# Weight pieces 7 and 8 and a first tap move to chunk 3 of the first phase

### What is the reference?

```python
# x: (2, 4096, 192); weight: (8, 7); w_in: (192, 2048); w_out: (2048, 192)
w = softmax(weight, axis=-1)
x = einsum('hk,bskhg->bshg', w, seven_last_tokens(x))      # 8 heads of 24 channels
x = x.reshape(8192, 192)

h = x @ w1_in                                              # layer 1
g = where(h >= 1, h, where(h <= -1, 0, (h + 1)**2 / 4))
x = g @ w1_out

r = maximum(x @ w2_in, 0)                                  # layer 2
return (s * (r * r) + b) @ w2_out
```

### What was edited?

In the first phase ScalarE rounds pieces 7 and 8 and multiplies block 1's first tap after the square of chunk 3 and ahead of the rounding of chunk 2, and no longer before the relu of chunk 4. VectorE scales the taps at the end of chunk 2's turn, works on piece 7 in chunk 3's turn between second(2) and low(2), keeps piece 8 before chunk 4's g, and does the second tap (m(0, 1)) behind chunk 4's g. At chunk 6 it does piece 9 ahead of three taps and not behind them. VectorE's phase gets the argument `between`, which ScalarE's phase had.

```diff
 # ScalarE
             phase(0, None, 0, 0, blk=0, extras=e,
-                  between={1: [w(5), w(6)]},
-                  early={4: [w(7), w(8), lambda: tap0(0)], 6: [w(9), w(10)], 8: [w(11), lambda: tap0(1)],
+                  between={1: [w(5), w(6)], 3: [w(7), w(8), lambda: tap0(0)]},
+                  early={6: [w(9), w(10)], 8: [w(11), lambda: tap0(1)],
                          10: [lambda: round_mixed_rem(1, X1, None)], 14: [lambda: round_mixed(1, X1, None)]})
 # VectorE, phase()
                     if j == 3 and layer == 0 and opening(blk):
                         second(S0 + 2, 0)
+                    for f in (between or {}).get(j, ()):
+                        f()
                     if j % 2:
                         low(layer, S0 + j - 1, 0, (x_hi[1], x_lo[1]) if ends and j == CH - 1 else None)
 # VectorE, the first phase
             e = {1: [w(3)],
-                 4: [scale_taps, w(7), w(8), m(0, 1)],
-                 6: [m(0, 2), m(0, 3), m(0, 4), w(9)],
+                 4: [w(8)],
+                 6: [w(9), m(0, 2), m(0, 3), m(0, 4)],
                  8: [w(10), m(0, 5), m(0, 6), m(1, 1)],
 ...
-            phase(0, None, 0, 0, blk=0, early=e, extras={2: [w(5), w(6)]})
+            phase(0, None, 0, 0, blk=0, early=e, between={3: [w(7)]},
+                  extras={2: [w(5), w(6), scale_taps], 4: [m(0, 1)]})
```

More of the change, by code:

```diff
@@ L697, in weights_lo, with phase @@
                                             ALU.subtract).then_inc((w1_lo_done, w2_lo_done)[layer], 1)
-            def phase(layer, before, S0, P0, blk=None, blk_before=None, early=None, extras=None, ends=False):
+            def phase(layer, before, S0, P0, blk=None, blk_before=None, early=None, between=None, extras=None, ends=False):
                 for j in range(CH):
```

### Where does the old version spend its time?

How to read it: one execution, slowest core, us unless ns; L and a number is a source line. 1 busy time by engine, 2 the same in 40 slices (tenths; PEclk the granted TensorE clock), 3 DMA queues, 4 the chain that set the end, 5 groups by cost and what they waited for, 6 DMA issues and landing times.

```text
span 1125.3 us, 22857 instructions
## 1 busy us (share of the span) xinstructions
PE 1117.8 (99%) x9728; PEld 917.3 (82%) x9728; DVE 858.7 (76%) x778; ACT 692.0 (61%) x691; POOL 3.4 (0%) x16
## 2 busy tenths in 40 slices
PE   9999999999999999999999999999999999999998
PEld 5788888888888888888888888888888888888886
DVE  8998888677787877877788677787777877666665
ACT  6877765576555756556655666556655566665544
POOL 1000000000000000000000000000000000000000
PEclk9999999999999999999999999999999999999999
DMA  5121100000000000000000100001000000000000
GB/s 159 29 67 52 44 1 1 30 29 1 1 1 29 29 1 1 1 29 29 1 1 1 39 20 1 1 10 49 1 1 1 1 29 1 1 1 1 29 1 29
DMA packets 13044, 21.30 MB, mean 19 GB/s; under 512 B 1184, under 2 KB 5792, under 8 KB 12960
## 3 DMA queue, kind: packets, MB, share of 16 engines
q1 hardware_dynamic: 12800, 19.86, 6.0%
q10 hardware_dynamic: 96, 0.13, 0.0%
q0 software_dynamic: 64, 0.00, 0.0%
HBM read 13.70 MB, written 6.29 MB: 18 GB/s over the span
## 4 chain that ended last, share of the span: by engine, by line
PE 97%; DVE 1%; ACT 1%; issue 0%; DMA 0%; SPq 0%; ACTq 0%
PE acc L940 30%; PE h L834 30%; PE acc_rem L951 20%; PE h L847 15%; PE acc L1095 1%; DVE g L581 0%; ACT r L357 0%; DVE g L561 0%; DVE g L569 0%; DMA xraw_rem<-in_x 0%; PE acc L980 0%; DVE g_lo L593 0%; ACT shared L547 0%; ACT r L365 0%; ACT g_hi L379 0%
## 5 line engine op out<-in xcount | busy, mean ns | idle before, releaser
L572 DVE SCALAR_TENSOR_TENSOR g<-r,scale,h 128x1024 f32<-128x1024 f32 x128 | 161.9, 1278 | 94.2 <-ACT r L360 94.2
L381 ACT ACTIVATE g_hi<-g,shift 128x1024 fp32r<-128x1024 f32 x127 | 146.4, 1153 | 114.2 <-PE acc_rem L951 104.9
L357 ACT ACTIVATE r<-h,half 128x1024 f32<-128x1024 f32 x126 | 136.0, 1113 | 113.9 <-PE h L847 113.7
L360 ACT ACTIVATE r<-h 128x1024 f32<-128x1024 f32 x128 | 127.4, 1025 | 127.0 <-PE h L847 123.5
L940 PE MATMUL acc<-g_hi,dn_lo 64*128 64x512 f32 x1012 | 197.1, 386 | 0.0
L951 PE MATMUL acc_rem<-g_hi,dn_rem 64*128 64x512 f32 x1012 | 197.1, 386 | 0.0
L951 PE MATMUL acc_rem<-g_lo,dn_rem 64*128 64x512 f32 x1012 | 197.1, 386 | 0.0
L940 PE MATMUL acc<-g_lo,dn_hi 64*128 64x512 f32 x1012 | 197.1, 386 | 0.0
L940 PE MATMUL acc<-g_hi,dn_hi 64*128 64x512 f32 x1012 | 197.1, 386 | 0.0
L834 PE MATMUL h<-x_rem,up_rem_hi 64*128 64x512 f32 x1008 | 196.3, 386 | 0.0
L596 DVE SCALAR_TENSOR_TENSOR g_lo<-g,shift,g_hi 128x1024 fp32r<-128x1024 f32 x127 | 162.7, 1281 | 34.9 <-ACT g_hi L381 34.9
(11 more groups left out here) (174 smaller groups left out, 1377.6 us busy)
## 6 DMA issues: line engine op xcount, KB each, us to landing
xraw<-in_x SPq DMA_DIRECT2D x7, 518.0 KB, 4.3
out<-res SPq DMA_DIRECT2D x7, 512.0 KB, 3.2
stage<-in_moe_w_out SPq DMA_DIRECT2D x6, 384.0 KB, 3.7
xraw_rem<-in_x SPq DMA_DIRECT2D x14, 129.5 KB, 4.0
out<-res_rem SPq DMA_DIRECT2D x7, 256.0 KB, 3.6
stage<-in_moe_w_in SPq DMA_DIRECT2D x6, 256.0 KB, 4.6
stage<-in_moe_w_in SPq DMA_DIRECT2D x2, 512.0 KB, 5.6
xraw<-in_x SPq DMA_DIRECT2D x2, 256.0 KB, 3.0
```

The source lines that it names most:

```text
L357: nc.scalar.activation(r[k][:], h[k][:], ACT.Relu, scale=0.5, bias=half[:, 0:1]).then_inc(r_ready if two else relu_done[k], 1)
L360: nc.scalar.activation(r[k][:], h[k][:], ACT.Relu).then_inc(r_ready, 1)
L381: nc.scalar.activation(dst[:], g[k][:], ACT.Identity, bias=shift[:, 0:1]).then_inc(hi_ready, 1)
L572: nc.vector.scalar_tensor_tensor(g[k][:], r[k][:], scale[:, 0:1], h[k][:], ALU.mult, ALU.mult).then_inc(h_used, 1)
```

### How fast was the old version?

| | before |
|---|---|
| time, median of 3 runs (lowest to highest) | 1126.63 us (1126.63 to 1127.68) |
| the profiled execution: its own time | 1127.26 us |
| the profiled execution: its span | 1125.3 us |
| TensorE matmul busy | 1117.8 us (99%) |
| VectorE busy | 858.7 us (76%) |
| ScalarE busy | 692.0 us (61%) |
| chain of waits that ended last | PE 97%, DVE 1%, ACT 1% |
| granted TensorE clock | 1.0 (9 in all 40 slices) |

### What happened to the run time?

The kernel needs nearly the same time, 0.15% less.

| | before | after |
|---|---|---|
| time, median (lowest to highest), 22 runs each | 1127.24 us (1126.59 to 1127.97) | 1125.59 us (1125.05 to 1126.27) |
| span of the profiled execution | 1125.3 us | 1124.2 us |
| TensorE, first matmul of chunk 4 to first of chunk 8 | 48.28 - 28.78 = 19.50 us | 47.09 - 29.29 = 17.80 us |
| from there to the end of the span | 1077.02 us | 1077.11 us |

The ratio of after to before is 0.9985, with a 95% interval of 0.9979 to 0.9991: 1.65 us faster. The forecast was 1124.8 us, with a range of 1124.2 to 1126.0 us. The stretch from chunk 4 to chunk 8 is 1.70 us shorter, and what lies behind it is as long as before, to within 0.1 us.

The account below looks back on a forecast made before the run. TensorE, busy 99% of the span, was taken to bound the kernel; 2.2 us of stalls won minus 0.3 us at chunk 2's down projection made 1.9 us, giving 1124.8 us, range 1124.2 to 1126.0.

Parts of the forecast that it names:

- The size of what could be won: TensorE around chunks 6 and 7: 13 steps from 37.24 to 42.39 us take 5.15, not 2.95; 2.2 us at most, restarts included.
- ScalarE's order as the cause: ScalarE idles 2.52 us before rounding chunk 2, then 2.6 us of pieces 7, 8 and first tap delay chunk 4's relu.
- The cost at chunk 2's g_lo: Tap scaling on VectorE delays chunk 2's g_lo by 0.25 us; TensorE stalls 0.2 to 0.3 us at its down projection.
- The stall before chunk 7: VectorE's read of chunk 5 ends near 39.0 us, TensorE wants it about 39.05; this second stall shrinks to at most 0.1.
- The slack at later chunks: Later chunks move earlier on all three engines together, and their slack stays.
- The sum: Whole kernel: 2.2 us won minus 0.3 us lost at chunk 2's down projection gives 1.9 us, 0.17%.
- the 0.2% that had been called likeliest: Kernel time within 0.2% of before, chance 0.82; faster by over 0.2% had 0.15, slower 0.03.
- The way in which it was said to turn out slower: Moved work waits (piece 8's load, scaled taps), ScalarE rounds chunk 2 over 2 us late: about 1129 us; slower: chance 0.03.

### Why was the prediction right?

**Main cause.** The change made the kernel 1.65 us faster (0.9985, 0.9979 to 0.9991) because VectorE reads chunk 4's h early enough for TensorE to begin chunk 6 without waiting. Before, TensorE stood idle 1.20 us before chunk 6 and 0.43 us before chunk 7; after, its matmuls are no longer listed with either wait, and of the second only 0.17 us is left. From the first matmul of chunk 4 to the first of chunk 8 TensorE needs 17.80 us instead of 19.50. All that comes behind is unchanged: from there to the end of the span it is 1076.94 to 1077.11 us in all twelve traces of this study.

**The size of what could be won: right.** The prediction counted TensorE's steps, 13 of them in 5.15 us where 2.95 was usual, and so put the loss at 2.2 us instead of the 1.63 us that the idle columns add up to. A kernel in which both remaining stalls were taken away as well had a stretch of 17.33 us, 2.17 us below before, and no more small gaps. The difference to 1.63 is the restart (the step behind a stall is 0.34 us, not 0.23) and the part of each stall that the drawn length of the matmuls covers.

**ScalarE's order as the cause: right, but only one half of it.** The prediction said that ScalarE could do 2.6 us of weight and tap work in its 2.52 us of idle time. With ScalarE's two weight pieces moved alone, nothing was won (stretch 19.54 us), because the first tap, which stands before chunk 4's relu, waits for the taps that VectorE scales, and the relu started no earlier. With all of ScalarE's moves and the early scaling, but VectorE's other work in its old place, 1.04 us were won, since VectorE then came late to chunk 4's g. With VectorE's moves alone the kernel took 3.38 us more than before, since VectorE waited 3.02 us for a weight that ScalarE had not yet rounded. The engines run their lists in order: the high part, the scaling and the low part have to move together for the whole gain. The Trainium skill says this of the two engines in "TensorE: Matmul & The Clock Gate", "Architectural detail": they are strict first-in, first-out. The trace before agrees: chunk 4's h was complete at 31.99 + 0.39 = 32.38 us and chunk 2's g_lo, for which its relu waits too, at about 33.2, and the relu, listed behind the weights and the tap, began at 35.31.

**The cost at chunk 2's g_lo: right in kind, a little small.** The scaling ahead of chunk 3's g was said to delay g_lo by 0.25 us and TensorE by 0.2 to 0.3. It delayed VectorE by 0.27 us, g_lo by 0.30 and TensorE by 0.34. With the scaling moved to before chunk 0, where VectorE was idle anyway, the stretch fell to 17.54 us and this loss went. With a further piece of weight work ahead of it, that g_lo came 0.85 us later and the stretch grew by 0.87 us: there is no slack in that place.

**The stall before chunk 7: the term that was mis-sized.** It was put at no more than 0.1 us and measured 0.17. The prediction compared the end of VectorE's read with the moment at which TensorE's matmul was due. But TensorE loads its weights one step, 0.23 us, ahead of the matmul, and this load is what waits: it was due at about 39.44 us and came at 39.71, right behind the end of VectorE's read at 39.65. The matmul, due at about 39.67 us, came 0.04 us late, and the step behind it took 0.11 us longer than usual. The path to that read was also a little longer than forecast: chunk 4's relu started 4.80 us after chunk 4's first matmul and not 4.72, and the read of chunk 5 ended after 10.36 us and not 10.22. With chunk 4's relu freed of its wait for chunk 2's g_lo (0.40 us) the whole chain behind it came earlier, this stall was gone and the stretch was 17.58 us.

**The moves that did nothing.** The second tap behind chunk 4's g and the new order at chunk 6 brought nothing: undone, the stretch was 17.81 us. So the 0.66 us that VectorE's moves give on top of ScalarE's and the scaling come from piece 7's low part ahead of g_lo. The slack at later chunks stayed, as was forecast.

**The sum.** Forecast 2.2 - 0.3 = 1.9 us; measured 1.70 in the stretch and 1.65 in the time. The two remaining stalls cost 0.34 + 0.17 = 0.51 us and not 0.3. The time itself came out 0.79 us above the 1124.8 us forecast, and most of that is not the change: the forecast lies 1.9 us under the 1126.63 us that the first three runs of the kernel before had given, and over 22 runs its median is 1127.24, 0.61 us higher. The outcome, faster by 0.15%, lay inside the 0.2% that had been called likeliest. The way in which it was said to turn out slower, ScalarE rounding chunk 2 late because work moved ahead of that rounding has to wait, occurred in no kernel here. The slowdown with VectorE's moves alone is its counterpart on VectorE: there the work moved ahead of g_lo had to wait.

**Noise.** The median moves by some tenths of a microsecond for reasons outside the change. Across the profiled executions the first matmul of the first layer started between 12.96 and 14.65 us, though the program before it is nearly the same; 1.7 us of scatter, the size of the effect. The traces show where it arises: the matmuls of the tap mix, from about 5 us on, start some 0.85 us apart at first and 0.43 us apart later. In the earliest of the starts the short steps begin at 7.75 us, in the latest at 10.73. The granted clock is listed as 1.00 throughout, so what ends the long steps stays open. The stretch of unaltered kernels agreed to 0.01 us (17.80 and 17.79), which is why the small steps were read there.

### What carries over to other kernels?

Where engines work off a fixed list, look for an engine that idles shortly before it is late, and fill that idle time with the work that stands behind it; but follow each moved item to its producer and its consumer on the other engine and move all of them, or the idle time only changes its place. Count the steps of the bounding engine between two marks, before and after, rather than adding up its idle rows: this shows losses of 0.2 us that the matmul rows do not list as idle time, and separates versions that total times cannot. Compare a releaser's end with the time of the weight load and not of the matmul that it feeds.

### What did the runs show of the hardware?

The price of a stall of TensorE isn't proportional to its length. After idle times of 1.20 and 0.43 us close together (the kernel before), and of 0.84 us (piece 8 too ahead of g_lo), the granted clock stayed at 1.0 and steps at 0.23 us. With one of 3.01 us (VectorE's order alone) it fell to 0.50, that is 1.2 instead of 2.4 GHz, while TensorE still stood idle, and stayed there until TensorE had worked for about 6 us, with steps of 0.43 us; this added 2.7 us. With one of 2.08 us (piece 8 ahead of g_lo and piece 7 computed twice) the clock was 1.0 during the idle time; steps of 0.43 us began 1.1 us behind the restart (from 36.70 us), ended 3.4 us later and added 1.6 us. What in between decides was not settled here. The Trainium skill, in "TensorE: Matmul & The Clock Gate", Part 1, has these two levels and a clock that falls after idleness; both traces agree, though in the second the fall came only when TensorE was at work again. The loss differs from run to run: with VectorE's order alone the profiled execution took 1131.31 us at a mean granted clock of 0.996, the nine others 1129.49 to 1130.82 us at 0.997 to 0.998. This fits a median that rose by 3.38 us where the profiled stretch rose by 3.97. In the kernel with the idle time of 2.08 us the mean granted clock was 0.998 in all ten runs.
